# Interleaving the start of a feed-forward with the end of a recurrent attention, on one core

**Profiler page.** The page is one execution under the profiler, slowest core; times in us unless marked ns, Lnnn a source line. Parts: engine busy times, 40 slices in busy tenths (PEclk is TensorE's granted clock), DMA queues, the critical chain, the costliest instruction groups (busy, mean ns, idle before and its releaser), DMA issues.

```text
span 2781.7 us, 50051 instructions
## 1 busy us (share of the span) xinstructions
PE 2452.2 (88%) x22055; PEld 2169.1 (78%) x22055; DVE 1602.9 (58%) x2475; ACT 918.7 (33%) x1485; POOL 255.2 (9%) x199
## 2 busy tenths in 40 slices
PE   2466665666799999999999999999999999999999
PEld 1365555555678888789999999998999999999898
DVE  6999999899598888663344333333333333333333
ACT  3244432443398999621111111111111111111111
POOL 0000000000066666400000000000000000000000
PEclk8566665657699999999999999999999999999999
DMA  2012220221240000100000000000000000000001
GB/s 79 2 37 62 62 62 11 75 62 39 67 170 1 1 1 1 46 23 1 23 24 0 23 23 23 0 23 23 1 23 24 1 23 23 23 1 23 1 12 57
DMA packets 62280, 82.03 MB, mean 29 GB/s; under 512 B 27504, under 2 KB 44144, under 8 KB 62064
## 3 DMA queue, kind: packets, MB, share of 16 engines
q1 hardware_dynamic: 62064, 78.83, 8.6%
HBM read 64.67 MB, written 14.16 MB: 28 GB/s over the span
## 4 chain that ended last, share of the span: by engine, by line
PE 76%; DVE 16%; issue 4%; ACT 3%; DMA 1%; SPq 0%; POOL 0%; DVEq 0%; ACTq 0%
PE bank L822 23%; PE bank L823 23%; PE bank L824 23%; DVE W L430 5%; DVE KQ L430 3%; DVE entry L430 2%; ACT W L619 1%; PE bank L363 1%; DVE blk L562 1%; PE bank L399 1%; PE bank L376 1%; DVE TOT L430 1%; PE bank L312 1%; DVE QK L430 1%; DMA entry<-in_a_im 1%
## 5 line engine op out<-in xcount | busy, mean ns | idle before, releaser
L1185 ACT ACTIVATE Hh<-bank 128x512 fp32r<-128x512 f32 x384 | 229.6, 598 | 1315.3 <-PE bank L824 1315.3
L1133 DVE SCALAR_TENSOR_TENSOR Hl<-bank,Hh 128x512 fp32r<-128x512 f32 x384 | 265.4, 691 | 522.4 <-ACT Hh L1185 522.0
L822 PE MATMUL bank<-W2h,Hh 128*128 128x384 f32 x1536 | 514.2, 335 | 0.0
L824 PE MATMUL bank<-W2h,Hl 128*128 128x384 f32 x1536 | 514.1, 335 | 0.0
L823 PE MATMUL bank<-W2l,Hh 128*128 128x384 f32 x1536 | 513.6, 334 | 0.0
L1149 DVE SCALAR_TENSOR_TENSOR acc<-bank,Pw,acc 128x384 f32<-128x384 f32 x336 | 207.7, 618 | 412.9 <-PE bank L824 412.0
L824 PE MATMUL bank<-x_rest,W1l 128*128 128x512 f32 x960 | 374.9, 390 | 0.0
L823 PE MATMUL bank<-x_rest,W1h 128*128 128x512 f32 x960 | 374.7, 390 | 0.0
L822 PE MATMUL bank<-x_rest,W1h 128*128 128x512 f32 x960 | 373.9, 389 | 0.0
L822 PEld LDWEIGHTS bank<-W2h,Hh 128*128 128x128 f32 x1536 | 288.4, 188 | 3.1
L823 PEld LDWEIGHTS bank<-W2l,Hh 128*128 128x128 f32 x1536 | 288.4, 188 | 3.1
(11 more groups left out here) (158 smaller groups left out, 3641.6 us busy)
## 6 DMA issues: line engine op xcount, KB each, us to landing
entry<-in_moe_w SPq DMA_DIRECT2D x32, 768.0 KB, 5.4
x_rest<-x_store SPq DMA_DIRECT2D x10, 768.0 KB, 12.0
entry<-in_a_re SPq DMA_DIRECT2D x8, 576.0 KB, 6.8
entry<-in_a_im SPq DMA_DIRECT2D x8, 576.0 KB, 5.8
entry<-in_q SPq DMA_DIRECT2D x8, 576.0 KB, 6.5
K<-in_k SPq DMA_DIRECT2D x8, 576.0 KB, 7.8
Vs<-in_v SPq DMA_DIRECT2D x8, 576.0 KB, 6.4
x_store<-yh SPq DMA_DIRECT2D x16, 288.0 KB, 3.6
```

The lines of the kernel that those rows point to most:

```text
L822: pe.matmul(out, ah, bh, start=first, stop=False)
L824: return pe.matmul(out, al, bh, start=False, stop=last)
L1133: ve.scalar_tensor_tensor(out=Hl[hb][:, f, :], in0=bank[f][:, :], scalar=0.0, in1=Hh[hb][:, f, :].bitcast(F32), op0=ALU.max, op1=ALU.subtr ...
L1185: ac.activation(Hh[hb][:, f, :], bank[f][:, :], ACT.Relu).then_inc(A.sem, A.tick("hidden_high", u, n, f))
```

**Timings so far.**

| | us |
|---|---|
| time, median of 3 | 2786.87 |
| the profiled execution's own time | 2783.04 |
| its span | 2781.7 |
| TensorE matmul busy | 2452.2 (88%) |
| VectorE busy | 1602.9 (58%) |
| ScalarE busy | 918.7 (33%) |
| mean granted TensorE clock | 0.903 |

**Task.**

```python
# 1. attention with a complex decay per step; B=4, H=8, S=768, D=48
for t in range(S):
    new_re = ar * S_re - ai * S_im;  new_im = ar * S_im + ai * S_re
    S_re, S_im = new_re + outer(k[t], v[t]), new_im
    y[t] = q[t] @ S_re
x = y as (3072 tokens, 384)
# 2. feed-forward with a rational activation, w_in 384x2048, w_out 2048x384
h = x @ w_in
P = a0 + a1*h + a2*h**2 + a3*h**3
Q = 1 + |b0|*|h| + |b1|*h**2
x = (P / (Q + 1e-6)) @ w_out
# 3. eight experts, all applied to all tokens, weights from 8 Sinkhorn rounds
P = sinkhorn(exp(x @ w_gate - max))
out = sum_e P[:, e] * (relu(x @ w1[e]) @ w2[e])
```

**Patch.**

- The vectors `a` are loaded ahead of the constants, and ScalarE loads its function table before it waits for anything.
- The feed-forward's buffers are placed once, at addresses that attention's buffers share, so that those it needs first overlap nothing still in use. The weights are held in eight separate pieces.
- Pieces 0 to 3 are split by ScalarE and VectorE within the last unit instead of after it; the pieces behind them are loaded earlier.
- The last unit's `tail` is no longer run alone: each engine takes 1, 1, 1, 3 and 2 of its 8 parts in the feed-forward's steps -1 to 3. The meeting of all engines is gone; single waits stand in its place.
- Ahead of the experts, the logits are turned by transposes of 16 columns, and VectorE adds the two halves (a copy and an addition), where a matmul with a folding matrix did both.

```diff
--- before.py
+++ after.py
...
+EARLY_Q = 3
...
+WEAVE_SPLIT = (0, 1, 0, 1, 0, 0, 1, 0, 1, 0)
+END_STEPS = {-1: 1, 0: 1, 1: 1, 2: 3, 3: 2}
...
+    with ExitStack() as place:
+        x_rest = sb(place, "x_rest", [P, NTT - 1, 2, KD, TT], F32R)
+        ab_b, uq_b = (sb(place, n, [P, 2, TT]) for n in ("ab", "uq"))
+        p_b = sb(place, "p", [P, RING, TT])
+        gh_b, gl_b = (sb(place, n, [P, 2, TT], F32R) for n in ("gh", "gl"))
+        Wi_h, Wi_l, Wo_h, Wo_l = [], [], [], []
+        for q in range(N_PIECE):
+            for w, part, shape in ((Wi_h, "Wi_h", [P, KD, FQ]), (Wi_l, "Wi_l", [P, KD, FQ]), (Wo_h, "Wo_h", [P, RQ, D]), (Wo_l, "Wo_l", [P, RQ, D])):
+                w.append(sb(place, f"{part}{q}", shape, F32R))
...
+    def split_high(j):
+        src, high, _ = piece(j)
+        ac.wait_ge(L_piece[j % 2].sem, L_piece[j % 2].at("piece", j))
+        ac.copy(high, src).then_inc(A.sem, A.tick("split", j))
+
+    def split_low(j):
+        src, high, low = piece(j)
+        ve.wait_ge(A.sem, A.at("split", j))
+        ve.tensor_tensor(low, src, high.bitcast(F32), ALU.subtract).then_inc(V.sem, V.tick("split", j))
...
-    for c, dst, src in ((0, ident[:, :], io["ident"]), (1, masks[:, :, :], io["masks"]),
-                        (2, small[:, 0:4], io["moe_a"].partition_broadcast(P)), (3, small[:, 4:6], io["moe_b"].partition_broadcast(P))):
+    for dst, key in ((entry[:, 0:NAT], "a_re"), (entry[:, NAT:2 * NAT], "a_im")):
+        sp.dma_start(dst, io[key][0, 0:HU].rearrange("h (g t) d -> (h g) (t d)", t=SEG)).then_inc(L_a.sem, L_a.tick("a", 0))
+    for dst, src in ((ident[:, :], io["ident"]), (masks[:, :, :], io["masks"]),
+                     (small[:, 0:4], io["moe_a"].partition_broadcast(P)), (small[:, 4:6], io["moe_b"].partition_broadcast(P))):
         sp.dma_start(dst, src).then_inc(L_const.sem, L_const.tick("consts"))
-    for eng in (pe, ve, ac, po):
-        eng.wait_ge(L_const.sem, L_const.at("consts"))
-    ve.tensor_tensor(fold[:, :], ident[0:2 * E, 0:E], ident[0:2 * E, E:2 * E], ALU.add).then_inc(V.sem, V.tick())
-    ve.memset(ones[:, :], 1.0).then_inc(V.sem, V.tick())
-    ve.memset(one, 1.0 + 1e-6).then_inc(V.sem, V.tick())
     ve.memset(nudge, NUDGE).then_inc(V.sem, V.tick())
     ve.memset(zero, 0.0).then_inc(V.sem, V.tick())
     ve.memset(unit_, 1.0).then_inc(V.sem, V.tick())
-    ve.memset(three_halves, 1.5).then_inc(V.sem, V.tick())
-    ve.tensor_scalar(small[:, 0:4], small[:, 0:4], -1.0, None, ALU.mult).then_inc(V.sem, V.tick("constants"))
+    ve.memset(three_halves, 1.5).then_inc(V.sem, V.tick("constants"))
+    ve.memset(ones[:, :], 1.0).then_inc(V.sem, V.tick())
+    ve.memset(one, 1.0 + 1e-6).then_inc(V.sem, V.tick())
     ac.add_instruction(mybir.InstLoadActFuncSet(name=nc.get_next_instruction_name(), act_func_set_id=LN_EXP_SET))
-    ac.activation(small[:, 4:6], small[:, 4:6], ACT.Abs).then_inc(A.sem, A.tick())
+    for eng in (pe, ve, po):
+        eng.wait_ge(L_const.sem, L_const.at("consts"))
+    ve.tensor_scalar(small[:, 0:4], small[:, 0:4], -1.0, None, ALU.mult).then_inc(V.sem, V.tick("factors"))
...
+            def early_splits():
+                for j in range(4):
+                    split_low(j)
+                    yield
...
-                woven(unit(u), (tail(u - 1) if u else iter(()), LATER + WEAVE_TAIL), (natural(u + 1) if u + 1 < NU else iter(()), WEAVE_NATURAL))
-            for _ in tail(NU - 1):
-                pass
+                if u + 1 < NU:
+                    woven(unit(u), (tail(u - 1) if u else iter(()), LATER + WEAVE_TAIL), (natural(u + 1), WEAVE_NATURAL))
+                else:
+                    woven(unit(u), (tail(u - 1), WEAVE_TAIL), (early_splits(), WEAVE_SPLIT))
+            return tail(NU - 1)
...
+            def early_splits():
+                ac.wait_ge(V.sem, V.at("k_turned", NU - 1, 1))
+                for j in range(4):
+                    split_high(j)
+                    yield
...
-            load_a(0)
             load_qk(0)
             load_v(0)
             sp.wait_ge(V.sem, V.at("k_turned", 0, 1))
             load_a(1)
             load_qk(1)
             for u in range(NU):
+                if u == NU - 1:
+                    for j in range(2):
+                        sp.wait_ge(V.sem, V.at("split", j))
+                        load_piece(j + 2)
...
+            for j in range(2, 2 * EARLY_Q):
+                sp.wait_ge(V.sem, V.at("split", j))
+                load_piece(j + 2)
...
+        tensor_end = tensor_attention()
+        vector_end = vector_attention()
+        scalar_end = scalar_attention()
...
-        Wi_h, Wi_l = (sb(st, n, [P, KD, FF1], F32R) for n in ("Wi_h", "Wi_l"))
-        ab_b, uq_b = (sb(st, n, [P, 2, TT]) for n in ("ab", "uq"))
-        p_b = sb(st, "p", [P, RING, TT])
-        gh_b, gl_b = (sb(st, n, [P, 2, TT], F32R) for n in ("gh", "gl"))
-        Wo_h, Wo_l = (sb(st, n, [P, NF1, D], F32R) for n in ("Wo_h", "Wo_l"))
-        all_meet("attention")
...
+        sb(st, "feed_forward", [P, (NTT - 1) * 2 * KD * TT + 12 * TT + N_PIECE * 4 * KD * FQ])
...
-            return j if 2 <= j < 2 * N_PIECE and s < NF1 else None
+            return j if 4 <= j < 2 * N_PIECE and s < NF1 else None
+
+        def some_of(end, s):
+
+            for _ in range(END_STEPS.get(s, 0)):
+                next(end)
...
+                if s >= 2:
+                    some_of(tensor_end, s)
                 if f < NF:
                     tile, fb = divmod(f, NF1)
+                    if f == 0:
+                        pe.wait_ge(A.sem, A.at("off_diagonal", NU - 1, N_BLOCKS - 1))
...
+                if s < 2:
+                    some_of(tensor_end, s)
...
+                    if f == 0:
+                        pe.wait_ge(A.sem, A.at("k_natural", NU - 1, NCH - 2))
+                        pe.wait_ge(V.sem, V.at("y_low", NU - 1, 3))
...
-                    split(split_at(s))
+                    if split_at(s) == 2 * EARLY_Q:
+                        ac.wait_ge(T.sem, T.at("y", NU - 1, 3))
+                        ac.wait_ge(V.sem, V.at("state", NU - 1, NCH - 2))
+                    split_high(split_at(s))
...
+                some_of(scalar_end, s)
...
-            for c in (T, V, A, G):
-                sp.wait_ge(c.sem, c.at("attention"))
-            for j in range(2 * N_PIECE - 2):
+            for j in range(2 * EARLY_Q, 2 * N_PIECE - 2):
                 sp.wait_ge(V.sem, V.at("split", j))
                 load_piece(j + 2)
+            sp.wait_ge(T.sem, T.at("y", NU - 1, 3))
+            sp.wait_ge(L_x.sem, L_x.at("x", NU - 1))
...
-                ins = pe.matmul(bank[7][:, n * E:(n + 1) * E], lgT[:, n * P:(n + 1) * P], fold[:, :], start=True, stop=True)
+                ins = pe.matmul(bank[7][:, n * 2 * E:(n + 1) * 2 * E], lgT[:, n * P:(n + 1) * P], ident[0:2 * E, 0:2 * E],
+                                is_transpose=True, start=True, stop=True)
...
-                lg = bank[7][:, 0:NT * E]
+                lg = bank[7][:, 0:NT * 2 * E].rearrange("p (n c e) -> p n c e", c=2, e=E)
                 ve.wait_ge(T.sem, T.at("logits_turned"))
-                ve.reduce_max(small[:, 7:8], lg, AX_X).then_inc(V.sem, V.tick("row_max"))
+                settled(ve.tensor_copy(Pw[:, :, :], lg[:, :, 0, :]))
+                settled(ve.tensor_tensor(Pw[:, :, :], Pw[:, :, :], lg[:, :, 1, :], ALU.add))
+                ve.reduce_max(small[:, 7:8], Pw[:, :, :].rearrange("p n e -> p (n e)"), AX_X).then_inc(V.sem, V.tick("row_max"))
...
```

More of the change, by code:

```diff
@@ L128, in build @@
     Wg_hl = sb(ctx, "Wg_hl", [P, KD, 2, E], F32R)
-    fold = sb(ctx, "fold", [2 * E, E])
     neg_a = [small[:, i:i + 1] for i in range(4)]
@@ L153, in load_piece, with piece @@
                          io["moe_w_out"].rearrange("(f p) d -> p f d", p=P)[:, q * RQ:(q + 1) * RQ, :]).then_inc(L.sem, L.tick("piece", j))
+    def piece(j):
+        q, kind = divmod(j, 2)
+        if kind == 0:
+            return piece_place[0].rearrange("p (k f) -> p k f", k=KD), Wi_h[q][:, :, :], Wi_l[q][:, :, :]
+        return piece_place[1].rearrange("p (f d) -> p f d", d=D), Wo_h[q][:, :, :], Wo_l[q][:, :, :]
+    def split_high(j):
[6 more added lines that the diff above has]
+        ve.tensor_tensor(low, src, high.bitcast(F32), ALU.subtract).then_inc(V.sem, V.tick("split", j))
     def load_x(n):
@@ L189, in build @@
         yh, yl = (sb(st, n, [P, HU // 2, S], F32R) for n in ("yh", "yl"))
+        KQ = [sb(st, f"KQ{i}", [HD2, 2 * HU * S]) for i in range(2)]
         K = sb(st, "K", [P, NAT])
@@ L193, in build @@
         M2 = sb(st, "M2", [P, SEG, 2, HD])
-        KQ = [sb(st, f"KQ{i}", [HD2, 2 * HU * S]) for i in range(2)]
+        PG = sb(st, "PG", [P, 2, NGRP + 1, HD])
+        SPX = sb(st, "SPX", [P, 2, HD])
+        X0 = sb(st, "X0", [HD, 2, HU, NSEG])
+        EX = sb(st, "EX", [HD, 2, HU, NSEG])
+        TOT = sb(st, "TOT", [HD2, HU * S // 2 - HC * 2])
         MT = sb(st, "MT", [HD2, HU * S])
         AT = sb(st, "AT", [P, HC, CH])
```

(48 more changed lines are left out.)

**Estimate beforehand.** TensorE was taken to bound the filled feed-forward, at about 4.0 us a step, and ScalarE the ramp before it. The terms 9 - 2 + 1.8 - 0.5 gave 8.3 us off, so 2778 us, range 2769 to 2785.

**Outcome.** Change in run time: -0.43%.

| | before | after |
|---|---|---|
| time, median | 2786.26 us (6 runs, 2785.00 to 2788.45) | 2775.11 us (6 runs, 2773.24 to 2777.28) |
| ratio | | 0.9957, 95% interval 0.9946 to 0.9968 |
| the profiled execution's own time | 2783.04 us | 2777.28 us |
| its span | 2781.7 us | 2776.0 us |

The change takes 11.15 us off. A second measurement of the same kernel gave 2774.39 us, a ratio of 0.9950 (0.9936 to 0.9964). Single executions spread by some microseconds, as will be seen, mostly in attention.

A forecast was written before the change was run, and what follows sets the result against it.

The forecast's parts named there:

- the two extra VectorE operations on the logits give back about 0.5 us: Ahead of the experts: VectorE's two added operations on the logits were claimed to cost about 0.5 us.
- The experts behind it are untouched: After the feed-forward: any microsecond by which its steady stretch starts earlier comes off the end, the experts staying the same.
- That takes off about 9 us: Ramp from the last unit's blocks to the first x matmul: 40.7 us falls to 30 to 32, about 9 off.
- ScalarE sets this pace: Ramp in the new order: ScalarE's waits, tail share, steps and weight splits determine the estimated 30 to 32 us.
- the way to a slower kernel: Ramp: last y falls behind activation work, piece 6's split blocks ScalarE, first x matmul comes no earlier; about 2793 us.
- about 2 us: Last unit: four splits put 3.8 us on VectorE in a chain with small gaps; about 2 us lost.
- About 1.8 us come off: Start: loads of a issued at 0.74 instead of 2.59 us, and the first ScalarE operation waits for them; 1.8 us saved.

**Why the prediction was right in its time and wrong in how it came about.**

The prediction was 2778 us, made of four terms: 9 us off the ramp into the feed-forward, 2 us lost to the early splits, 1.8 us off the start, 0.5 us lost to VectorE's two more operations on the logits. The measured time is 2775.11 us (0.9957 of before, 0.9946 to 0.9968), 11.15 us less against 8.3 in the sum. The direction and the range held; three of the four terms did not. That the sum came so near is luck: two gains that it didn't have, of about 8 and 4 us, stand in for a ramp that gave 3 to 5 of its 9 us and a start that gave nothing.

- **The main cause was priced with the wrong sign.** The largest single part of the gain is that the logits are turned by transposes instead of fold matmuls. The step "the two extra VectorE operations on the logits give back about 0.5 us" looked only at what the change adds to VectorE, not at what it takes from TensorE. With only this part put into the kernel before, the time fell from 2786.02 to 2778.08 us, by 7.9 us (ratio 0.9971, 0.9960 to 0.9983), where the whole change gives 11.2. TensorE, which starts the experts right behind it, was held for 6.94 us by the 24 fold matmuls of 16 x 128 by 16 x 8 (48 records) and is held for 1.57 us by the 24 transposes: 5.4 us. The rest is clock, and not all of it is the change's: expert matmuls behind the fold followed one another in 0.43 us, half clock, instead of 0.23, which makes 1.6 us up to the second tile (10.76 against 9.12 us), but three of six profiles with the transposes took 10.7 us there too. A further 1.6 us in that run's profile lie ahead of the turning, in matmuls that nothing changed (granted clock 1.00 against 0.84). The Trainium skill, in "TensorE: Matmul & The Clock Gate", section "Terms", says that a transpose mode on trn2 is four times faster for FP32; here the step from fold matmul to transpose is 6.94 to 1.57 us, a factor of 4.4 as measured, and an estimated 3.4 at full clock, if the 6.94 us are scaled by their mean granted clock of 0.77. So the trace is near that figure, though it compares 8 columns with 16. "The experts behind it are untouched" missed this too: their body is (1588.8 us in both profiles), their entry was not.
- **The ramp was mis-sized.** "That takes off about 9 us" (30 to 32 us from the last block copy to the first x matmul): it took 38.0 and 37.9 us in two profiles of the changed kernel, 40.9 before, so 3 us came off (5 us in two more profiles with the same ramp, 36.0 us at a higher granted clock, 0.91 against 0.85), and about 1 us more in the steps right behind. The step "ScalarE sets this pace" failed: in those 38.0 us ScalarE was busy for 24.0 and stood still for 14. The early splits and loads by themselves do nearly what I asked of the whole: with the last unit's tail run alone, ahead of the feed-forward, it took 33.0 us, and the time fell to 2768.06 us, 6.3 to 7.1 us below the woven kernel's two medians, and 5 to 7 us by the ratios, each to the kernel before as measured beside it. The weave gave that back; the stages of the profiles show 2 to 4 us of it, and where the rest arises isn't shown. VectorE and ScalarE work in order, and their states and y stand behind activation work and weight splits of later steps; TensorE, in order too, waited 6.75 us for a state, 1.36 us for the next and 3.15 us for the last y, while the high part of g had been begun 17.6 us before its use. The Trainium skill, in "PSUM — Partial Sum Buffer", section "Engine vs sequencer instructions", says that the queues of ScalarE, VectorE and GpSimdE are strictly first in, first out, and that matmuls start in program order; these waits agree. I had named this as the way to a slower kernel, as a whole, instead of putting part of it into the sum.
- **The splits' price was right, and a gain beside it was not seen.** Their cost of "about 2 us" holds: with VectorE's old order the last unit took 56.0 us with the splits, 53.5 and 54.2 without. But the diff also drops a delay: within the last unit, VectorE took each part of the next-to-last unit's tail one step later. With that delay put back the time rose from 2774.39 to 2778.28 us, the last unit took 56.0 us instead of 51.3 to 51.7, and TensorE waited for states 4.9 and 3.1 us instead of 1.9 and 0.3. Those 3.9 us more than pay for the splits; the intervals of the two times overlap (0.9936 to 0.9964 and 0.9948 to 0.9973), so the size is rough, and it is the waits that show the cause.
- **The start brought nothing.** "About 1.8 us come off" assumed that ScalarE's first operation sets the pace. It does start 3.8 us earlier, but VectorE, which must join after it, waits for the last constant, now behind a in the queue (10.93 us), and reaches a at 12.5 to 13.7 us in five profiles, against 12.3 with the old order. With the old order put back in the changed kernel the time was 2771.22 us, 3.2 to 3.9 us lower by the medians and 1.7 to 3.6 by the ratios; the start's own traces account for 0.2 to 1.4 of them, and for the rest no cause is shown.

The terms don't add up exactly: the turning is worth 7.9 us on the kernel before and, when taken out of the changed one, 3.7 to 4.4 us by the medians, 5 to 7 by the ratios, and 7 to 8.6 in the profiles' stretch. Without it the changed kernel still took 7.2 us less than the kernel before (2778.80 against 2786.02). What stays open is attention ahead of the last unit: it begins at 676.1 and 677.5 us in two profiles with the old code, and at 677.8 to 684.2 in six with the new placement of buffers, five of which load a first. The mean granted clock up to there is 0.66 or 0.67 in all eight, and VectorE is busy for 610.0 to 611.1 us, so neither tells the early from the late ones. Whether the placement plays a part was not tried.

**What to carry to other kernels.**

Price what a change takes away from the engine that everyone waits for, in rows of its own stretch, before what it adds to an idle one; here 24 small fp32 matmuls between two phases cost 5.4 us more than transposes did, more than the whole change to the ramp brought (3 to 5 us). Weaving two phases on engines that work in order pays only if the older phase's results, which the others wait for, are put ahead of the newer one's work; preparing the newer phase's data early took 7.8 us off the ramp here, and the weave lost 3 to 5 of them again. A load moved to the front saves nothing while a later engine of the same chain still waits for what was moved behind it.

**What the runs showed of the hardware that was not expected.**

- An fp32 matmul of 16 x 128 by 16 x 8 leaves two records and took 0.29 us (6.94 us for 24, at a mean granted clock of 0.77); an fp32 transpose of 16 x 128 leaves one and took 0.065 us (1.57 us for 24, at 1.00).
- Half clock came in short stretches that differ from execution to execution of the same code: behind the transposes, up to the second expert tile, it took 9.1 us at a granted clock of 1.00 in three profiles and 10.7 us at 0.84 in three others.
- Attention of the same code scattered by 6 us between five profiles (the last unit begins at 677.8 to 684.2 us) at the same mean granted clock, 0.66 or 0.67, and the same busy time of VectorE. What makes it stays open. From the second expert tile on, all eight profiles need 1588.7 to 1588.9 us.
